# Half of the pooled key and value rows by adding transfers, and four token sums on GpSimd

## What was changed

For batches 2 and 3 the sync engine loads only the first half (256 of 512 columns) of each pooled row. GpSimd then issues transfers that add the second half to it in place, and `pool_pairs` is gone for these batches; `pool_rest` waits for the transfers. GpSimd takes over the four token sums of the first unit from VectorE, at its steps 9, 10 and 11. The first weight block is loaded and summed at earlier steps, and the value blocks move from step 5 to 7 and from step 10 to 11.

```diff
--- before.py
+++ after.py
@@ -493,6 +493,7 @@
         s_ktwice, s_khalf = sem("k0_front_doubled"), sem("k0_odd_heads_copied")
         s_g = sem("rms_g_loaded")
         s_ksum, s_vsum, s_tree = sem("k_summed"), sem("v_summed"), sem("tree_level_made")
+        s_added = [sem(f"{x}_second_halves_added") for x in "kv"]
         s_vb, s_vbfront = sem("v_blocks_made"), sem("v0_front_blocks_made")
         s_vmidsum = sem("v0_middle_summed")
         s_kTm, s_kTc = sem("kT_made"), sem("kT_copied")
@@ -547,9 +548,10 @@
                     c0 = hi
                 if (b, kind) == (0, 1):
                     load_q(1)
-                sp.dma_start(dst[:, c0:RC - 1, :],
-                             rows_v[b, c0 * P:full, :].rearrange("(c p) x -> p c x", p=P)).then_inc(done, 16)
-                sp.dma_start(dst[0:LAST, RC - 1, :], rows_v[b, full:R, :]).then_inc(done, 16)
+                n = POOL * D if b < 2 else POOL * D // 2
+                sp.dma_start(dst[:, c0:RC - 1, 0:n],
+                             rows_v[b, c0 * P:full, 0:n].rearrange("(c p) x -> p c x", p=P)).then_inc(done, 16)
+                sp.dma_start(dst[0:LAST, RC - 1, 0:n], rows_v[b, full:R, 0:n]).then_inc(done, 16)
 
             def load_q(n):
                 if n >= 2:
@@ -716,8 +718,10 @@
                     load_kv(2, n - 5)
                 if n in (7, 9):
                     load_kv(3, n // 9)
-                if n in (11, 12):
-                    load_raw(made_at["r", n - 11])
+                if n == 5:
+                    load_raw(made_at["r", 0])
+                if n == 12:
+                    load_raw(made_at["r", 1])
                 if n == 13:
                     for m in EARLY:
                         load_raw(made_at[m])
@@ -839,6 +843,26 @@
                     pool.wait_ge(s_pad0, 1)
                 pool.wait_ge((s_k, s_v)[kind][b % 2], 32 * (b // 2 + 1))
 
+            def add_second_half(b, kind):
+
+                loaded(b, kind)
+                rows_v, t, n, full = (k_rows, v_rows)[kind], KV[b % 2][kind], POOL * D // 2, (RC - 1) * P
+                pool.dma_start(t[:, 0:RC - 1, 0:n], rows_v[b, 0:full, n:2 * n].rearrange("(c p) x -> p c x", p=P),
+                               accum_op=ALU.add).then_inc(s_added[kind], 16)
+                pool.dma_start(t[0:LAST, RC - 1, 0:n], rows_v[b, full:R, n:2 * n],
+                               accum_op=ALU.add).then_inc(s_added[kind], 16)
+
+            def token_sum(i):
+
+                b11, b12, b21, b22 = forms(0, 0, 0), forms(0, 0, 1), forms(0, 1, 0), forms(0, 1, 1)
+                t1, t2, t3, t4 = [xt[XHOME[0]][:, f, :, :] for f in range(4)]
+                out, one, other = ((t1, b12, b11), (t2, b22, t1), (t3, b22, b12), (t4, b21, t2))[i]
+                if i == 0:
+                    pool.wait_ge(s_xc, PT)
+                else:
+                    pool.wait_ge(s_xt, i)
+                pool.tensor_tensor(out, one, other, ALU.subtract).then_inc(s_xt, 1)
+
             def pool_pairs(b, kind, lo, hi):
                 t, n = KV[b % 2][kind], POOL * D // 2
                 return pool.tensor_tensor(t[:, lo:hi, 0:n], t[:, lo:hi, 0:n], t[:, lo:hi, n:2 * n], ALU.add)
@@ -1027,20 +1051,25 @@
 
                 for b in (2, 3):
                     for kind in (0, 1):
-                        if n == 4 * b - 6 + 2 * kind:
-                            loaded(b, kind)
-                            pool_pairs(b, kind, 0, 2)
-                            pool_pairs(b, kind, 2, 4)
-                            step(pool_pairs(b, kind, 4, RC))
-                        if n == 4 * b - 5 + 2 * kind:
+                        if n == 4 * b - 4 + 2 * kind:
+                            pool.wait_ge(s_added[kind], 32 * (b - 1))
                             pool_rest(b, kind)
-                if n == 5:
+                for b in (2, 3):
+                    for kind in (0, 1):
+                        if n == 4 * b - 5 + kind:
+                            add_second_half(b, kind)
+                if n in (3, 5):
+                    weight_sums(0, ((n - 3) // 2,))
+                if n == 7:
                     value_blocks(2)
+                if n == 9:
+                    token_sum(0)
+                    token_sum(1)
                 if n == 10:
+                    token_sum(2)
+                if n == 11:
+                    token_sum(3)
                     value_blocks(3)
-                    weight_sums(0, (0,))
-                if n == 11:
-                    weight_sums(0, (1,))
                 if n == 12:
                     ring_low(0, (0, 1))
                 if n == 13:
@@ -1161,7 +1190,7 @@
                         act.wait_ge(s_prod, NF * (last_unit[b - 1] + 1))
                     src = forms(p, *((0, 0), (1, 0), (1, 1))[f])
                 else:
-                    act.wait_ge(s_xt, 4 * b + (1, 3, 2, 4)[f - 3])
+                    act.wait_ge(s_xt, 4 * b + ((1, 3, 2, 4) if b else (1, 2, 3, 4))[f - 3])
                     src = xt[XHOME[b]][:, f - 3, :, :]
                 act.activation(xh[XHOME[b]][:, f, :, :], src, ACT.Copy).then_inc(s_xhi, 1)
 
@@ -1558,6 +1587,8 @@
                 else:
                     f = i - 4
                     dve.wait_ge(s_xhi, form_count(b, f))
+                    if b == 0 and f >= 3:
+                        dve.wait_ge(s_xt, 4)
                     dve.tensor_tensor(xl[XHOME[b]][:, f, :, :], (b11, b21, b22, t1, t2, t3, t4)[f],
                                       xh[XHOME[b]][:, f, :, :], ALU.subtract).then_inc(s_xlo, 1)
 
@@ -1836,8 +1867,6 @@
                         value_blocks(0)
                 elif what == "x":
                     scale_x(n)
-                    if 5 <= n < 9:
-                        token_part(0, n - 5)
                     if 9 <= n < 8 + NF:
                         token_part(0, 4 + XORDER[n - 9])
                 elif what == "pv":
```

## The computation

```python
def _attn_ref(q, k, v):                       # 4 batches, 8 heads, 576 tokens, 64 columns
    k_p = k.reshape(B, H, Sp, pool, D).mean(axis=3)      # pool = 8
    v_p = v.reshape(B, H, Sp, pool, D).mean(axis=3)
    scores = scale * np.matmul(q, k_p.transpose(0, 1, 3, 2))
    scores = scores - np.max(scores, axis=-1, keepdims=True)
    attn = np.exp(scores)
    attn = attn / (np.sum(attn, axis=-1, keepdims=True) + 1e-09)
    return np.matmul(attn, v_p).astype(np.float32)

def _moe_ref(x, w_gate, w_val, w_out, rms_g):  # 2304 tokens, 512 -> 1536 -> 512
    xn = x / np.sqrt(np.mean(x * x, axis=-1, keepdims=True) + 1e-06) * rms_g
    g, val = xn @ w_gate, xn @ w_val
    return ((g * (1.0 / (1.0 + np.exp(-g))) * val) @ w_out).astype(np.float32)

def _moe2_ref(x, w_in, w_out):                 # 512 -> 2048 -> 512
    h = x @ w_in
    return ((h * (1.0 / (1.0 + np.exp(-h)))) @ w_out).astype(np.float32)
```

## The kernel as it stood

| what | value |
|---|---|
| time, median of 3 runs | 857.6 us (857.34 to 858.31) |
| span of the profiled execution | 855.9 us |
| TensorE busy over the span | 847.4 us (99%) |
| VectorE, ScalarE, GpSimd busy | 553.8, 360.1, 421.6 us |
| 50 to 60 us: TensorE, VectorE, GpSimd busy | 10.00, 9.76, 9.59 us |
| TensorE's longest wait between 30 and 100 us | 0.47 us, at 64.01 us |
| mean square (L1010) and root (L1015) on GpSimd, mean of one | 224 and 552 ns |
| value blocks of batch 2 and of batch 3 on GpSimd, start | 48.79 and 69.66 us, 1.80 us each |
| issue of a load by the sync engine (L552, in the chain) | 0.56 us |

### Its profile

The page is one execution under the profiler, slowest core; times in us unless marked ns, Lnnn a source line. Parts: engine busy times, 40 slices in busy tenths (PEclk is TensorE's granted clock), DMA queues, the critical chain, the costliest instruction groups (busy, mean ns, idle before and its releaser), DMA issues.

```text
span 855.9 us, 14078 instructions
## 1 busy us (share of the span) xinstructions
PE 847.4 (99%) x5292; PEld 831.0 (97%) x5292; DVE 553.8 (65%) x835; ACT 360.1 (42%) x640; POOL 421.6 (49%) x415
## 2 busy tenths in 40 slices
PE   7999999999999999999999999999999999999998
PEld 7999999999999999999899899999999999999998
DVE  6789757876546579965654345569634798335873
ACT  4689745543221325555553222225333534134521
POOL 6898999883428480577673044280261700004300
PEclk9999999999999999999999999999999999999999
DMA  9971578778969987565779489997689748687762
GB/s 266 280 203 40 222 265 320 269 309 303 353 215 406 412 330 273 188 265 221 280 299 370 156 301 366 373 402 254 258 310 352 247 188 289 249 333 248 256 238 108
DMA packets 95203, 235.79 MB, mean 275 GB/s; under 512 B 23072, under 2 KB 69920, under 8 KB 83616
## 3 DMA queue, kind: packets, MB, share of 16 engines
q1 hardware_dynamic: 95136, 234.90, 75.7%
HBM read 164.10 MB, written 70.78 MB: 274 GB/s over the span
## 4 chain that ended last, share of the span: by engine, by line
PE 98%; DMA 1%; DVE 0%; ACT 0%; SPq 0%; issue 0%
PE ps L2028 17%; PE ps L2027 17%; PE ps L2026 17%; PE ps L2164 5%; PE ps L2163 5%; PE ps L2162 5%; PE ps L1948 4%; PE ps L2124 3%; PE ps L2123 3%; PE ps L2122 3%; PE ps L2093 3%; PE ps L2094 3%; PE ps L2092 3%; PE ps L1917 2%; PE ps L2068 2%; PE ps L2067 2%
## 5 line engine op out<-in xcount | busy, mean ns | idle before, releaser
L2026 PE MATMUL ps<-xh,wr 128*128 128x384 f32 x840 | 281.2, 335 | 0.0
L2028 PE MATMUL ps<-xh,wr 128*128 128x384 f32 x840 | 280.8, 334 | 0.0
L2027 PE MATMUL ps<-xl,wr 128*128 128x384 f32 x840 | 280.7, 334 | 0.0
L2027 PEld LDWEIGHTS ps<-xl,wr 128*128 128x128 f32 x840 | 157.7, 188 | 0.3
L2026 PEld LDWEIGHTS ps<-xh,wr 128*128 128x128 f32 x840 | 157.7, 188 | 0.3
L2028 PEld LDWEIGHTS ps<-xh,wr 128*128 128x128 f32 x840 | 157.6, 188 | 0.0
L2163 PE MATMUL ps<-ew,efh 128*128 128x256 f32 x336 | 95.1, 283 | 0.0
L2164 PE MATMUL ps<-ew,efl 128*128 128x256 f32 x336 | 95.1, 283 | 0.0
L2162 PE MATMUL ps<-ew,efh 128*128 128x256 f32 x336 | 95.1, 283 | 0.0
L1606 DVE TENSOR_TENSOR qt<-ps,qt 128x384 f32<-128x384 f32 x84 | 46.3, 556 | 49.4 <-PE ps L2028 49.4
L964 POOL TENSOR_TENSOR eh<-eh 128x768 f32<-128x768 f32 x8 | 17.2, 2170 | 122.8 <-DVE efl L1683 122.8
(11 more groups left out here) (198 smaller groups left out, 1770.3 us busy)
## 6 DMA issues: line engine op xcount, KB each, us to landing
wr<-ring_home SPq DMA_DIRECT2D x40, 1792.0 KB, 9.8
ring_home<-wr SPq DMA_DIRECT2D x20, 1792.0 KB, 8.0
ew<-ending_home SPq DMA_DIRECT2D x8, 2048.0 KB, 8.8
out_home<-wo SPq DMA_DIRECT2D x14, 1024.0 KB, 9.4
fw<-fold_home SPq DMA_DIRECT2D x8, 1536.0 KB, 7.5
ew<-out_home SPq DMA_DIRECT2D x24, 512.0 KB, 6.9
fw<-out_home SPq DMA_DIRECT2D x18, 512.0 KB, 6.5
ending_home<-eb SPq DMA_DIRECT2D x16, 512.0 KB, 10.7
```

Source lines behind the costliest of these rows:

```text
L2026: pe.matmul(out_ps, w_hi, x_hi, start=first and c == 0, stop=False, skip_group_check=True)
L2027: pe.matmul(out_ps, w_hi, x_lo, start=False, stop=False, skip_group_check=True)
L2028: ins = pe.matmul(out_ps, w_lo, x_hi, start=False, stop=c == 1, skip_group_check=True)
```

## Timing with the edit

The kernel now needs 2.4% more time.

The changed kernel took 879.74 us (877.72 to 879.90), against 857.47 us before: slower by a factor of 1.0245, 95% interval 1.0229 to 1.0262, or 22 us. The prediction of 864.6 us (860.5 to 870.0) had the direction right and a third of the size. One execution took 4809.62 us, with every matmul about four times as long; it is left out, and the trace read here is of another execution of the same kernel, at 879.56 us.

The account below looks back on a forecast made before the run. TensorE was taken to bound the attention steps; stops of 2.6 + 1 + 3.6 = 7.2 us, less at most 0.5 given back, led to 864.6 us, range 860.5 to 870, against 857.47 us before.

Parts of the forecast that it names:

- 0.5 us of slack: Attention steps: TensorE's one gap, so work taken from VectorE or GpSimd could give back under 0.5 us.
- nothing later gave anything back: Stages after attention: they keep TensorE 99% busy, so no lost time is won back there.
- all three stops that were named: Attention steps: late value blocks at tile 9 (2.6 us) and tile 13 (3.6), ScalarE's late second token sum (about 1).
- The rival: Attention steps: VectorE freed, ScalarE's squares several microseconds early, blocks in time, gap closed: 857.2 us; no chance of its own given.
- the two issues of a round of adding transfers: GpSimd before tile 9's value blocks: 2 us for the pair, within that tile's stall of about 2.6 us.
- full clock throughout: TensorE behind its stops: only the waits of 2.6, 1 and 3.6 us were summed, with nothing for a lower clock.
- ScalarE's wait for the second token sum: Between tiles 9 and 13: sum wanted at 66.69, ready 68.2 us at best; delay 1.5, about 1 reaching TensorE.
- Tile 13's stop: Attend matmuls of tile 13: batch 3's value blocks ready at 77.7 against 74.11 us, a stop of about 3.6.
- the stops at tiles 9 and 13: Attend matmuls waiting for value blocks made behind the mean squares of tiles 7 and 11: about 2.6 and 3.6 us.

## Looking back

### Why the prediction was wrong in size

**The main cause.** GpSimd works through one list in order, and the change made it deliver what TensorE needs later than TensorE can wait. Taken alone, the adding transfers cost most. GpSimd issues them, does one or two short things, and in three of the four rounds then stands still until they have landed, 5.9 to 9.5 us after issue for the large ones, and everything behind them in its list comes later by that. With the transfers alone the kernel took 873.6 us, 15 us over before. The second part is the token sums: with them alone, on GpSimd, it took 868.0 us, 9.4 over. Together, with the value blocks made early, they cost 21 us, less than the 15 and 9.4 added up, because a stop for one lets the other catch up: the stop for the second token sum was 3.95 us with the sums alone and 1.09 us where a 7.32 us stop for keys stood ahead of it. Taken out of the full change, each of the two gave back only some 6 us (879.7 to 873.7 us without the transfers, to 874.4 without the token sums).

| adding transfers | token sums on GpSimd | blocks at the late steps | us |
|---|---|---|---|
| no | no | no (the kernel before) | 857.5 to 858.6 |
| yes | no | no | 873.6 |
| no | yes | no | 868.0 |
| yes | no | yes | 874.4 |
| no | yes | yes | 873.7 |
| yes | yes | no | 879.8 |
| yes | yes | yes (the change) | 879.7 |

All but the first row also have the first weight sums at their earlier steps and the last halvings of the pooled sums one step later than before (4, 6, 8 and 10 in place of 3, 5, 7 and 9), and where the transfers are out, the pair sums stand at the transfers' steps. What these shifts cost by themselves was not tried, nor were the late blocks alone; the 15 and 9.4 us include the shifts.

**What was right.** TensorE bounded these steps with 0.5 us of slack, and nothing later gave anything back: the 21.9 us by which it is late after tile 13 stay to the end. Work taken from VectorE earned nothing that could be seen beside the loss. The direction and all three stops that were named came: tile 9 and tile 13 (the first tiles that attend with batches 2 and 3) waiting for their value blocks, and ScalarE for the second token sum. The rival, that ScalarE would run its squares several microseconds early, did not come at tile 9: the squares of tile 7 ended 2.0 us before TensorE's need, as before the change.

**The step that failed first: a price for issuing, none for landing.** The prediction counted the two issues of a round of adding transfers (2 us) and took the second halves of the rows to be there when needed. The issues were priced well: 1.44 us from the first issue to the next operation, and that operation then 2.62 us in place of 1.80. The landing was not priced at all, and it is the larger number. The trace of the kernel before had rows near it: plain loads of 512 KB landed 4.4 to 6.9 us after issue. TensorE waited 3.30 us for the keys of batch 2, which the prediction's sum does not have; GpSimd stood 4.48 us before it could make them, and with ordinary pair sums in the transfers' place this wait was gone. The same lateness (2.12 us for the values of batch 2) made the mean square ahead of tile 9's blocks start about 1.6 us late (squares ended at 59.42, it started at 60.98), which is most of why the stop there was 4.5 us and not 2.6. It is not the transfers alone: with pair sums of 3.2 us in their place, ahead of the same blocks, tile 9 waited 4.5 us too.

The Trainium skill, in "DMA: Bandwidth & Descriptors", section "Anatomy of one DMA — SWDGE (gpsimd) path", fits a transfer issued by GpSimd with 2.0 us plus its bytes over 436e3 per us; for 512 KB that is an estimate of 3.2 us. The trace does not agree for these: 5.9 to 9.5 us, and the measurement decides. They add, move in pieces of 1 KB and run beside other loads; which of these makes the difference was not tried. A plain load of 512 KB in the same pieces, the first halves of the values of batch 2 by the sync engine, landed 7.6 us after issue beside the first of them, so a late landing does not need the adding. In "Perfetto Trace Analysis", section "DMA Instruction — SWDGE (GPSIMD)", the Trainium skill says that the row of such an instruction ends when the descriptors are written and not when the data has moved; the trace agrees, with rows of 1.35 to 1.52 us and landings several times as far away.

**The second step that failed: full clock throughout.** A wait was counted as its own length. Behind each of the four stops the granted clock was at 0.50 for some microseconds. Three times the twelve attend matmuls took 2.8 to 3.3 us in place of 1.77, and those of tile 13, which lies in two batches, took 3.79 in place of 2.51. That is about 7.6 of the 21.9 us, a term that the prediction put at nothing. In the kernel before, where TensorE never waits longer than 0.47 us in these steps, the granted clock is full in all slices. The runs show both sides. With the value blocks made earlier, TensorE worked on at full clock behind a single wait of 1.27 us. With the transfers alone, the clock was at 0.50 from 1.6 us after the end of a single wait of 1.94 us, and the tile took 5.7 us in place of 4.2. Behind every single wait of 2.80 to 7.32 us in these runs the clock fell as well.

**The third: terms priced as if GpSimd were free when its input came.** ScalarE's wait for the second token sum was put at 1 us for TensorE and came to 2.2, since GpSimd started both sums 1.8 us late (78.22 us, where the squares' end and 0.8 us make 76.47). Tile 13's stop came out at 3.7 us against 3.6 by luck, through two errors that cancel. ScalarE's squares ended 2.9 us ahead of TensorE's need and not 0.9, as TensorE had been held up; but GpSimd began their mean square 2.2 us late, being busy with the values of batch 3 and the third token sum. With pair sums in place of the transfers and the order as changed, the squares ended only 1.3 us ahead, the mean square was again 2.2 us late, and tile 13 waited 5.4 us.

**Where the places of the blocks matter.** The prediction saw the stops at tiles 9 and 13 as the cost of making the blocks late. Made earlier, with all else as changed, they shrank those waits to 1.3 and 1.0 us, and the time stayed at 879.8 us: the stop for the landing of the next keys grew from nothing to 7.3 us. With pair sums in place of the transfers the same move was worth 5.7 us (873.7 to 868.0). A stop that another, larger one stands behind is not worth its own length.

### What to carry to other kernels

Price a transfer that an engine issues and then needs by the time to its landing, and put enough other work of that engine between the two; on an engine that works in order, whatever is behind the wait is late as well. When an engine off the critical path gets new work, list for each of its products when the bounding engine needs it, in order, and start each from when the engine is really free, not from when its input is there. Count a stop of TensorE of several microseconds with the half clock behind it, here about half as much again.

### What the runs showed of the hardware

The value blocks right behind an issue of adding transfers took 2.62 us in place of 1.80; but with the token sums back on VectorE those of batch 3 took 2.60 us with no issue right before them, so the issue is not shown to be the cause. Two adding transfers of a round overlap in their rows: at tile 9's place a round holds GpSimd up for 1.4 us before the next operation starts, less than the sum of its rows (2.7 us), and for 2.3 us where a mean square is next (75.10 to 77.41 us). Landings of the large transfers differ from round to round: in the change the keys of batch 3, beside which three weight loads of 512 KB ran, landed 9.5 us after issue, the keys of batch 2 8.1 us, the values of the two batches 5.9 and 6.0 us after it.
